# Attention scores over channels, then two MLPs: chunks of two tiles up to the held end, and products without q's remainder first

### What does this kernel compute?

```
qn = q / (norm(q, axis=tokens) + 1e-6); kn = k / (norm(k, axis=tokens) + 1e-6)   # q, k, v: 1 x 6016 x 256
s = kn.T @ qn / tau                          # 256 x 256, summed over the 6016 tokens
a = exp(s - rowmax(s)); a /= sum(a) + 1e-9
x = v @ a                                    # 6016 x 256
h = x @ w_in; x = (h * clip(h + 3, 0, 6) / 6) @ w_out            # 256 -> 2048 -> 256
x = (silu(x @ w_gate) * (x @ w_val)) @ w_out2                    # 256 -> 1536 -> 256
```

### Which lines change?

The chunks become one tile, eighteen of two, and the held four, four and two. The w_in pieces go behind the chunks 6 to 13. Outside the held end, PE runs a chunk's `with_gram` products as soon as k is cut and q rounded, and its rests when q's remainder is there. One filler stays of three. The held chunks' first four rests run between the first and the second held chunk; the column sums of q's squares are left in two slots and added up by PE.

```diff
-    FIRST = [1, 2, 2, 2, 2]
+    FIRST = [1] + [2] * 18
...
-    FILLERS = (3,)
+    FILLERS = (1,)
     BY_ACT = 2
-    WIN_AT = len(FIRST) + 1
+    WIN_AT = 6
...
@@ ACT: q_norms (behind q_sq_ready) now ahead of the copy of score[:, 0, :] (behind k_sq_ready)
@@ DVE, chunk(c, n)
-                cut_k = nc.vector.tensor_tensor(
+                nc.vector.tensor_tensor(
                     k_part(part, n, 1), split_channels(tiles_of(k_raw, c)),
-                    k_part(part, n, 0).bitcast(F32), ALU.subtract)
-                if c == 0:
-                    cut_k.then_inc(pair_cut, 1)
-                else:
+                    k_part(part, n, 0).bitcast(F32), ALU.subtract).then_inc(pair_cut, 1)
+                if c:
                     dve.wait_ge(q_hi_ready, c)
...
-                    dve.wait_ge(tau_loaded, 16)
-                    nc.vector.reciprocal(inv_tau[:, :], tau_t[:, :]).then_inc(inv_tau_ready, 1)
                     dve.wait_ge(sums_halved, 1)
                     dve.wait_ge(squared, c + 1)
-                    step(nc.vector.tensor_tensor(total[:, 0:2, :], total[:, 0:2, :],
-                                                 square[:, 0:2, :], ALU.add))
-                    after()
-                    nc.vector.tensor_tensor(total[:, 0, :], total[:, 0, :], total[:, 1, :],
-                                            ALU.add).then_inc(totals_ready, 1)
+                    nc.vector.tensor_tensor(total[:, 0:2, :], total[:, 0:2, :],
+                                            square[:, 0:2, :], ALU.add).then_inc(totals_ready, 1)
...
+            dve.wait_ge(tau_loaded, 16)
+            nc.vector.reciprocal(inv_tau[:, :], tau_t[:, :]).then_inc(inv_tau_ready, 1)
@@ PE, chunks ahead of the held ones
-                if c == 0:
-                    pe.wait_ge(pair_cut, 1)
-                else:
-                    pe.wait_ge(chunk_cut, c + 1)
+                pe.wait_ge(pair_cut, c + 1)
+                if c:
+                    pe.wait_ge(q_hi_ready, c)
                 for t in range(n):
-                    with_gram(c, t, 0, False)
-                    if c == 0:
-                        with_gram(c, t, 1, False)
-                        pe.wait_ge(chunk_cut, 1)
-                    last = score_rest(c, t, 0, False)
-                    if c:
-                        with_gram(c, t, 1, False)
-                    last = score_rest(c, t, 1, False)
+                    for m in range(CT):
+                        with_gram(c, t, m, False)
+                pe.wait_ge(chunk_cut, c + 1)
+                for t in range(n):
+                    for m in range(CT):
+                        last = score_rest(c, t, m, False)
@@ PE, held chunks
-            for c in held:
-                pe.wait_ge(chunk_cut, c + 1)
-                for t in range(chunk_tokens[c]):
-                    for m in range(CT):
-                        last = with_gram(c, t, m, c == CHUNKS - 1 and t == chunk_tokens[c] - 1)
-            last.then_inc(gram_done, 1)
...
-            rest(0, tiles[0:3], False)
+            for c in held:
+                pe.wait_ge(chunk_cut, c + 1)
+                for t in range(chunk_tokens[c]):
+                    for m in range(CT):
+                        last = with_gram(c, t, m, c == CHUNKS - 1 and t == chunk_tokens[c] - 1)
+                if c == CHUNKS - 1:
+                    last.then_inc(gram_done, 1)
+                elif c == held[0]:
+                    rest(0, tiles[0:CH], False)
+            rest(0, tiles[CH:CH + 1], False)
             pe.wait_ge(consts_ready, 6)
             pe.wait_ge(totals_ready, 1)
-            totals = q_sq[(CHUNKS - 2) % SQUARES]
+            slots = [(q_sq[(CHUNKS - 2) % SQUARES], t) for t in range(2)]
             for m in range(CT):
-                last = nc.tensor.matmul(Q_SQ[:, 2 * m:2 * m + 2], totals[:, 0, P * m:P * (m + 1)],
-                                        ones[:, 0:2], start=True, stop=True)
+                for n, (totals, t) in enumerate(slots):
+                    last = nc.tensor.matmul(Q_SQ[:, 2 * m:2 * m + 2],
+                                            totals[:, t, P * m:P * (m + 1)], ones[:, 0:2],
+                                            start=n == 0, stop=n == len(slots) - 1)
             last.then_inc(q_sq_ready, 1)
-            rest(0, tiles[3:], True)
+            rest(0, tiles[CH + 1:], True)
+            rest(1, tiles[0:1], False)
             pe.wait_ge(q_diag_ready, CT)
...
-            rest(1, tiles[0:len(tiles) - 3], False)
+            rest(1, tiles[1:len(tiles) - 2], False)
             transpose_e(0)
-            rest(1, tiles[len(tiles) - 3:], True)
+            rest(1, tiles[len(tiles) - 2:], True)
```

### Where does the old version spend its time?

How to read it: one execution, slowest core, us unless ns; L and a number is a source line. 1 busy time by engine, 2 the same in 40 slices (tenths; PEclk the granted TensorE clock), 3 DMA queues, 4 the chain that set the end, 5 groups by cost and what they waited for, 6 DMA issues and landing times.

```text
span 1155.6 us, 14487 instructions
## 1 busy us (share of the span) xinstructions
PE 1151.8 (100%) x5298; PEld 968.9 (84%) x5298; DVE 571.8 (49%) x851; ACT 497.6 (43%) x824; POOL 46.2 (4%) x44
## 2 busy tenths in 40 slices
PE   9999999999999999999999999999999999999999
PEld 8888888888888888888888888888888888888998
DVE  8966345345435535535534544543553553553443
ACT  8876334334424424424433433442442442443342
POOL 0264100000000000000000000000000000000000
PEclk9999999999999999999999999999999999999999
DMA  9930000000001001001000000000100100000000
GB/s 366 331 95 1 1 19 19 1 18 18 0 0 36 0 0 36 0 0 36 0 0 18 18 0 18 18 0 0 36 0 0 32 0 0 19 1 1 19 1 14
DMA packets 58377, 33.90 MB, mean 29 GB/s; under 512 B 49008, under 2 KB 53232, under 8 KB 58352
## 3 DMA queue, kind: packets, MB, share of 16 engines
q1 hardware_dynamic: 57776, 32.91, 9.2%
q10 hardware_dynamic: 576, 0.66, 0.2%
HBM read 27.39 MB, written 6.16 MB: 29 GB/s over the span
## 4 chain that ended last, share of the span: by engine, by line
PE 100%; DVE 0%; DVEq 0%; issue 0%; POOL 0%; POOLq 0%
PE ps L995 55%; PE pair L1029 22%; PE y L1029 16%; PE ps L885 2%; PE ps L891 1%; PE ps L893 1%; PE y L1085 1%; PE pair L976 0%; PE y L976 0%; PE y L873 0%; PE pair L1085 0%; PE ps L1108 0%; PE pair L1066 0%; PE pair L1051 0%; DVE y_nat L824 0%; PE y L942 0%
## 5 line engine op out<-in xcount | busy, mean ns | idle before, releaser
L585 ACT ACTIVATE act_hi<-act_full 128x512 fp32r<-128x512 f32 (+1 forms) x336 | 209.5, 624 | 348.4 <-DVE act_full L807 204.2
L784 DVE TENSOR_TENSOR act_lo<-act_full,act_hi 128x512 fp32r<-128x512 f32 (+1 forms) x336 | 232.7, 693 | 232.5 <-ACT act_hi L585 232.5
L807 DVE TENSOR_TENSOR act_full<-factor,ps 128x512 f32<-128x512 f32 (+1 forms) x144 | 97.5, 677 | 227.5 <-PE ps L995 226.1
L795 DVE SCALAR_TENSOR_TENSOR act_full<-factor,ps 128x512 f32<-128x512 f32 (+1 forms) x192 | 129.4, 674 | 102.8 <-ACT factor L566 101.8
L566 ACT ACTIVATE factor<-ps 128x512 f32<-128x512 f32 (+1 forms) x192 | 113.2, 589 | 140.5 <-PE ps L995 140.4
L995 PE MATMUL ps<-vt_hi,eff_hi 128*128 128x512 f32 (+1 forms) x384 | 147.7, 385 | 0.0
L995 PE MATMUL ps<-vt_hi,eff_lo 128*128 128x512 f32 (+1 forms) x384 | 147.7, 385 | 0.0
L576 ACT ACTIVATE factor<-ps 128x512 f32<-128x512 f32 (+1 forms) x144 | 84.6, 588 | 142.8 <-PE ps L995 141.4
L995 PE MATMUL ps<-vt_lo,eff_hi 128*128 128x512 f32 (+1 forms) x384 | 145.7, 384 | 0.0
L1029 PE MATMUL pair<-act_hi,mid_hi 128*128 128x512 f32 (+1 forms) x378 | 145.6, 385 | 0.0
L1029 PE MATMUL pair<-act_hi,mid_lo 128*128 128x512 f32 (+1 forms) x378 | 145.6, 385 | 0.0
(11 more groups left out here) (152 smaller groups left out, 1343.9 us busy)
## 6 DMA issues: line engine op xcount, KB each, us to landing
out<-y_nat SPq DMA_DIRECT2D x45, 128.0 KB, 2.1
v_nat<-in_v SPq DMA_DIRECT2D x44, 128.0 KB, 2.5
k_raw<-in_k SPq DMA_DIRECT2D x9, 512.0 KB, 8.8
q_raw<-in_q SPq DMA_DIRECT2D x9, 512.0 KB, 9.7
win_raw<-in_moe_w_in SPq DMA_DIRECT2D x8, 256.0 KB, 10.0
mid_raw<-in_moe_w_out SPq DMA_DIRECT2D x4, 512.0 KB, 6.4
gate_raw<-in_moe_w_gate SPq DMA_DIRECT2D x2, 768.0 KB, 8.3
val_raw<-in_moe_w_val SPq DMA_DIRECT2D x2, 768.0 KB, 7.0
```

The lines of the kernel that those rows point to most:

```text
L585: nc.scalar.activation(act_hi[:, slot, 0:w], act_full[t % 2][:, 0:w], ACT.Copy)\
L784: nc.vector.tensor_tensor(act_lo[:, slot, 0:w], act_full[t % 2][:, 0:w], act_hi[:, slot, 0:w].bitcast(F32), ALU.subtract)\
L795: nc.vector.scalar_tensor_tensor(act_full[t % 2][:, 0:w], factor[:, 0:w], 1.0, H[bank_of(b)][:, 0:w], ALU.min, ALU.mult)\
L807: nc.vector.tensor_tensor(act_full[t % 2][:, 0:w], factor[:, 0:w], H[bank_of(b + 1)][:, 0:w], ALU.mult)\
```

### How long did it take before?

| | |
|---|---|
| time, median of 3 runs | 1157.44 us (1157.13 to 1157.64) |
| profiled execution, its own time and its span | 1157.46 us, 1155.6 us |
| PE busy, share of the span | 100% |
| busy in 10 to 40 us | PE 30.00 of 30, DVE 29.91, ACT 29.46 |
| one `with_gram` product, start to start of the next | 0.23 us |
| one `score_rest` product, the same | 0.12 us |
| a tile's six products | 0.93 us |
| a filler matmul behind the first chunk (3 of them 0.67 us) | 0.22 us |
| wait of PE for the last held chunk's cut | 0.22 us |
| first product of chunk 1, first of the held chunks | 7.66 us, 41.38 us |

### What was expected?

The tensor engine has no slack, so a last cut 3.0 us late reaches the path: 3.0 - 0.9 + 0.6 - 0.4 = 2.3 us at most. Predicted 1159.5 us, range 1157.4 to 1161.2.

### What happened to the run time?

Change in run time: +0.24%.

| | before | after |
|---|---|---|
| time, median | 1157.32 us (12 runs) | 1159.98 us (12 runs, 1159.80 to 1160.98) |
| ratio to before | | 1.0024, 95% interval 1.0016 to 1.0031 |
| profiled execution, its own time and its span | 1157.46, 1155.6 us | 1159.96, 1158.2 us |
| first product of chunk 1 | 7.66 us | 6.41 us |
| first product of the held chunks | 41.38 us | 42.05 us |

The account below looks back on a forecast made before the run.

Parts of the forecast that it names:

- 2.3 us at most: Whole path: 3.0 us of late last cut, less 0.9, plus 0.6, less 0.4; the rest of the kernel untouched.
- The rates: Chunks of two: scalar engine 1.62 us, 2.14 with a piece; vector engine 1.80, 3.44 for four; tensor engine 1.87.
- The lead hides this: At chunk 14, handed over at 30.7 us: tensor engine arrives about 31.5, so products without q's remainder hide the delay.
- Two fillers less: Kernel start: dropping two fillers saves 0.45 us, but only moves the wait.
- the credit: Held chunks: four rests moved between them fill 0.93 us of the tensor engine's wait, so 0.9 us is taken off.
- an addition saved on VectorE: Column sums after the last cut: two slots save one vector addition, about 0.4 us.
- the longer column sums: Column sums in two slots: four more matmuls on the tensor engine, 0.58 us, booked as 0.6.
- The chances: Whole kernel: faster by over 0.2% 0.05, within 0.2% 0.51, slower by over 0.2% 0.44.
- the late cut: Held end: the last cut starts at 47.2 us instead of 44.23, 3.0 us later.
- The 1.8 us for the pieces: Chunk 14: scalar engine, with eight pieces in a row, hands over at 30.7 us; unhindered vector engine at 28.9.

### Why was the prediction close, and where its sum was off?

**What set the time.** The change splits the chunks before the held end into chunks of two tiles and puts the rounding of a w_in piece behind eight of them in a row. This makes VectorE's last cut begin at 47.05 us instead of 44.23, and the kernel slower by 2.7 us (1157.32 to 1159.98 us, ratio 1.0024, interval 1.0016 to 1.0031). The kernel before with the chunks of two and their pieces, and nothing else of the change, took 1160.38 us; the change with chunks of four took 1157.39 us, no different from before. Of the loss, 1.4 us are the pieces: with their rounding moved behind the chunk loop the change took 1158.59 us. The other 1.3 us are in the main the smaller chunks: with chunks of four in their place, and the pieces likewise behind the loop, it took 1157.61 us, 1.0 us less, and the 0.3 us that are left are within the noise of the kernel before. The split is good to a few tenths of a microsecond only.

**The prediction** was 1159.5 us, from rates: ScalarE with a piece needs 2.14 us for a chunk of two, VectorE 1.80, TensorE 1.87; so ScalarE delays VectorE by 1.8 us by chunk 14, the smaller chunks delay it by 1.2 us more, and the last cut begins at 47.2 us, 3.0 us late. Of these, 2.3 us at most were to arrive on the path.

- *The rates held.* ScalarE took 2.13 us and began chunk 14 at 29.94 us (30.0 forecast); VectorE took it over at 30.62 (30.7 forecast) and began the last cut at 47.05. The rates of one chunk, multiplied out along the chain of two engines, gave the start of the last cut, some 40 us later, to within 0.2 us. One rate was misread at little cost: the 3.44 us taken for VectorE's own time on a chunk of four is ScalarE's with a piece (2.93 + 0.52 us), which VectorE followed in the kernel before; without waits VectorE takes 3.40.
- *"The lead hides this."* That TensorE starts a chunk without q's remainder was to keep it from waiting inside the chunks of two. It did nearly so: undisturbed, at the 1.874 us a chunk of chunks 2 to 11 and from chunk 2's 8.36 us on, chunk 14 would have begun at 30.85 us, and it began at 31.37. Nothing was gained by it, since the held chunks then wait 1.04, 0.34 and 0.22 us for the whole cut.
- *Two fillers less* start chunk 1 at 6.41 instead of 7.66 us, 1.25 us earlier. Of this 0.45 us are the fillers, as forecast; the other 0.8 us are chunk 0's own products, which took 1.01 us instead of 1.78 (0.12 instead of 0.21 us for one of 256 columns). So it was in all five profiled kernels with one filler, and not in the two with three; why is open. None of it arrives: the held products begin 0.67 us later than before. This step was right in kind.
- *The step that was mis-sized is the credit.* The prediction took off 0.9 us because four tiles' rests, moved in between the held chunks, fill TensorE's wait there; it took off 0.4 us for an addition saved on VectorE, and added 0.6 us for the longer column sums. The moved rests gave back about 0.2 us, not 0.9. The column sums wait for VectorE and not for TensorE's rests: the last cut came 2.82 us late, the saved addition gave back 0.46, and the sums began 2.36 us late (46.85 to 49.21 us), however many rests were done by then. They held TensorE 0.44 us longer (0.88 for 0.44 us, start to start). Between them and the softmax's first transposes stand 26 products of rests where there were 28, at 0.12 us each, which fits the rest: the transposes came 2.82 - 0.46 + 0.44 - 0.24 = 2.56 us late (51.33 to 53.89 us). So the "2.3 us at most" was passed.
- *The chances* leaned to a change within 0.2% (0.51), and the measured 0.24% lies just over that. That 1159.5 us came within 0.5 us is in part luck: the credit was 0.7 us too large, and the late cut (3.0 for 2.82 us) and the longer sums (0.6 for 0.44 us), both booked too high, made up for some of it.
- *The 1.8 us for the pieces* were right as a delay (30.62 against 28.69 us, 1.9) but not as what their removal returned, 1.4 us. In the profiled execution with the pieces out of the way a late load of k at chunk 2 put VectorE 0.4 us behind, and later ScalarE caught up with the loads, which cost VectorE another 0.2 us; its last cut began at 45.69 us, where VectorE without these waits would have been at 45.1. A wait that is taken away can uncover the next one.

**Why the smaller chunks cost VectorE time.** Its three passes over 512 columns begin 0.60 us apart, over 1024 columns 1.13 us apart. Fourteen chunks of two take 14 x 1.80 = 25.2 us, and seven of four, measured without waits, 23.8 us: 1.4 us for 21 instructions more. The Trainium skill, Vector Engine (DVE) Microarchitecture Reference, 5.2 Measured stream behaviour on trn2, puts an instruction at 1.0417 ns per column plus about 75 ns after queue overlap, which by estimate gives 608 and 1142 ns, and 21 x 75 ns = 1.6 us for the split. The trace, with 0.60, 1.13 and 1.4 us, agrees to within 0.2 us.

**Why ScalarE has no room for a piece.** Its three passes over 512 columns take 1.61 us from start to start, and a piece 0.52 us; VectorE's 1.80 leaves 0.19 us per chunk. With four tiles ScalarE needs 2.93 us, and a piece overfills what is left of VectorE's 3.40 by only 0.05 us. The Trainium skill, ScalarE: Activation LUTs, What ACT_TABLE_LOAD costs, gives 186 ns plus 0.833 ns per column for an activation without pointer operands, and an overlap of about 93 ns: by estimate 612 ns long and 520 ns apart for 512 columns. The trace agrees for the rounding of q, the squares and the pieces (0.61 to 0.65 us long, 0.52 apart); the cast of k, 0.64 to 0.70 us long and 0.55 to 0.57 ahead of the next, is slower than that.

**Left open.** The full change is 0.4 us faster than the chunks of two alone (1159.98 against 1160.38 us). Of this 0.1 us is the start of the last cut (47.05 against 47.14 us), and the rest lies behind it: from the last cut to the first transposes the two kernels with the old held end take 7.1 us, and the change and two of its variants 6.84. So it belongs to the new held end and not to the products that are taken first; with chunks of four 0.3 us are too little to be told from noise. Which part of the held end gives it was not tried. By the first product of the MLPs the change is 2.67 us late (65.03 against 62.36 us), 0.1 us more than at the transposes; a wait of some 0.15 us for w_in's remainders is seen there in the trace, and was not tested.

### What carries over to other kernels?

Where three engines take turns on a chunk and their rates lie close to each other (here 1.61, 1.80 and 1.87 us a chunk), work out each one's time per chunk with everything that rides on it, the odd job included: a job that fits beside a large chunk need not fit beside a small one, and its delay stays until an engine with room to spare takes it back. Splitting chunks in two saves nothing where the consumer already runs without gaps, and costs a price per instruction on the engine that cuts (here 1.4 us for 21 more on VectorE). When a credit is booked for work that fills a wait, check what the next step on the path waits for: here it waited for another engine, and the work done early was worth 0.2 us of 0.9.

### What was not expected of the hardware?

Late loads near the start moved the end of one whole execution. With chunks of four and all the rest of the change, ScalarE waited 1.42 us for a load of k at chunk 2 and 0.93 us at chunk 8; the last cut began 1.6 us later than in the same kernel with the pieces behind the loop, and the execution took 1158.99 us against a median of 1157.39. VectorE, at 3.40 to 3.44 us a chunk of four, has next to no idle time in which to make up for a delay. Where ScalarE had run ahead, a later load mattered little: with the pieces behind the loop it waited 2.46 us for a load of q at the second held chunk, and VectorE lost 0.2 us.
